# Four-bit selection rounds on bf16 place values instead of fp32 thresholds

**Trace summary.** One profiled execution on the slowest core, in us unless ns is written; L12 is line 12 of the kernel. 1 busy time (PEld: TensorE's weight loads), 2 busy tenths in 40 slices (PEclk: granted clock), 3 DMA queues, 4 the chain that ended last, 5 costly groups with the idle time before them and its releaser, 6 DMA issues.

```text
span 1777.8 us, 35623 instructions
## 1 busy us (share of the span) xinstructions
PE 1596.1 (90%) x12748; PEld 1469.1 (83%) x12748; DVE 1106.5 (62%) x2265; ACT 677.6 (38%) x1322; POOL 472.7 (27%) x441
## 2 busy tenths in 40 slices
PE   2899999997679999999999972699999999989998
PEld 0788889886279999999999972588888897979998
DVE  1464435223666776676677666887777778686751
ACT  0223333211046676676666640223131313131331
POOL 1121211100044434434434410305050413222252
PEclk7899999776589999999999985799999999999999
DMA  8667754655034444444444420111111111212210
GB/s 228 199 191 224 234 174 118 173 169 188 25 85 142 132 124 136 136 131 125 142 130 121 141 72 29 49 49 59 49 59 51 56 59 49 67 41 75 79 59 30
DMA packets 117286, 195.51 MB, mean 110 GB/s; under 512 B 16141, under 2 KB 94478, under 8 KB 113142
## 3 DMA queue, kind: packets, MB, share of 16 engines
q1 hardware_dynamic: 96134, 142.36, 25.1%
q0 software_dynamic: 21056, 51.80, 10.6%
HBM read 139.92 MB, written 54.19 MB: 109 GB/s over the span
## 4 chain that ended last, share of the span: by engine, by line
PE 76%; DVE 17%; DMA 3%; issue 2%; SPq 1%; ACT 0%; POOLq 0%; POOL 0%; DVEq 0%
PE ps L1173 15%; PE ps L1154 15%; PE ps L1250 10%; PE ps L1236 6%; PE ps L1017 6%; DVE region_b L599 3%; PE ps L1213 3%; PE ps L1041 3%; PE ps L1192 2%; DVE hidden_low L1755 2%; PE ps L1089 2%; PE ps L1027 2%; PE ps L1002 2%; PE ps L991 2%; PE ps L1062 2%
## 5 line engine op out<-in xcount | busy, mean ns | idle before, releaser
L945 POOL DMA_INDIRECT region_a<-rows_mixed,rows_of_tile_now x92 | 137.8, 1498 | 377.3 <-DVE rows_of_tile_now L1680 267.7
L960 POOL DMA_INDIRECT region_b<-rows_after_moe,rows_of_expert x80 | 97.3, 1217 | 501.5 <-DVE rows_of_expert L701 479.6
L1173 PE MATMUL ps<-tile_w_high,tile_hidden_high 128*128 128x264 f32 x736 | 212.9, 289 | 0.0
L1154 PE MATMUL ps<-tile_x_high,tile_w_high 128*128 128x256 f32 x736 | 209.4, 285 | 2.0 <-issue 2.0
L1154 PE MATMUL ps<-tile_x_low,tile_w_high 128*128 128x256 f32 x736 | 209.4, 284 | 0.0
L1154 PE MATMUL ps<-tile_x_high,tile_w_low 128*128 128x256 f32 x736 | 209.3, 284 | 0.0
L1173 PE MATMUL ps<-tile_w_low,tile_hidden_high 128*128 128x264 f32 x736 | 209.0, 284 | 0.0
L1173 PE MATMUL ps<-tile_w_high,tile_hidden_low 128*128 128x264 f32 x736 | 208.8, 284 | 0.0
L1250 PE MATMUL ps<-expert_w_high,hidden_high 128*128 128x256 f32 (+1 forms) x640 | 190.5, 298 | 0.0
L1697 DVE TENSOR_TENSOR tile_w_low<-region_a,tile_w_high 128x1024 fp32r<-128x1024 f32 x92 | 114.0, 1240 | 119.3 <-ACT tile_w_high L1381 118.9
L1250 PE MATMUL ps<-expert_w_low,hidden_high 128*128 128x256 f32 (+1 forms) x640 | 184.5, 288 | 0.0
(11 more groups left out here) (231 smaller groups left out, 3970.8 us busy)
## 6 DMA issues: line engine op xcount, KB each, us to landing
region_a<-in_moe_w SPq DMA_DIRECT2D x46, 1024.0 KB, 5.4
region_c<-in_moe_w SPq DMA_DIRECT2D x16, 1024.0 KB, 6.3
rows_after_moe<-region_a SPq DMA_DIRECT2D x46, 260.0 KB, 2.4
region_b<-stage_out SPq DMA_DIRECT2D x80, 128.0 KB, 3.0
stage_out<-region_a POOLq DMA_DIRECT2D x80, 128.0 KB, 3.4
region_a<-in_moe_w POOLq DMA_DIRECT2D x8, 1024.0 KB, 7.0
region_b<-in_moe_w SPq DMA_DIRECT2D x8, 1024.0 KB, 11.9
stage_out<-region_b SPq DMA_DIRECT2D x24, 320.0 KB
```

Of the source, the lines that this page charges most:

```text
L945: pool.indirect_dma_start(xs[:, s, :], None, rows1, bass.IndirectOffsetOnAxis(ap=idx_now[:, s:s + 1], axis=0), bounds_check=TP * GC, oob_i ...
L960: pool.indirect_dma_start(xg[0:m, q, :], None, rows2, bass.IndirectOffsetOnAxis(ap=list_i[0:m, q:q + 1], axis=0), bounds_check=NT * P - 1, ...
L1154: last = pe.matmul(ps[:, 1 + f // 2, f % 2 * TR:(f % 2 + 1) * TR], w[:, k, f * P:(f + 1) * P], x[:, k, :], start=(n == 0), stop=(n == len( ...
L1173: last = pe.matmul(ps[:, 5 + s, 0:DG], h[:, f, s * P:(s + 1) * P], w[:, f, :], start=(f + n == 0), stop=(f == KF - 1 and n == 2))
```

**Starting point.**

| what | us |
|---|---|
| median of 3 runs | 1783.94 |
| the profiled execution, its own time | 1779.8 |
| span of its profile | 1777.8 |
| TensorE busy | 1596.1 (90%) |
| VectorE busy | 1106.5 (62%) |
| chain that ended last: TensorE, VectorE | 76%, 17% |

**Task.**

```python
def _moe2_ref(x, w_gate, w1, w2):
    N, D, E, F = (9984, 256, 8, 1024)
    cap = N // E
    logits = x @ w_gate
    flat = logits.flatten()
    order = np.argsort(-flat)
    assigned = -np.ones(N, dtype=np.int64)
    counts = np.zeros(E, dtype=np.int64)
    for idx in order:
        tok, e = (int(idx) // E, int(idx) % E)
        if assigned[tok] >= 0 or counts[e] >= cap:
            continue
        assigned[tok] = e
        counts[e] += 1
        if (assigned >= 0).all():
            break
    out = np.zeros((N, D), dtype=np.float32)
    for e in range(E):
        mask = assigned == e
        h = np.maximum(x[mask] @ w1[e], 0.0)
        out[mask] = h @ w2[e]
    return out.astype(np.float32)
```

**Modification.** The keys are no longer compared in fp32. Before the search, a key is turned into an integer that sorts as the float does, and its first four bits, plus 8, are written as a bf16 "place value". Each round compares the place values with a constant bf16 table that holds 1 to 15; the table is laid out digit by digit with the tokens innermost, and so is the result `geb`. While the count runs, the next four bits are prepared as a fraction behind the place value (`ahead`); when the number of reached digits is known, it is subtracted and the rest is multiplied by 16. TensorE reads `geb` in the same order of columns as before (token column, then digit), through a rearranged view of the new layout.

```diff
-        geb = tail1(NTP * NTH // 2).bitcast(BF16).rearrange("p (c j) -> p c j", j=NTH)
+        geb = tail1(NTP * NTH // 2).bitcast(BF16).rearrange("p (j c) -> p j c", j=NTH)
+        digits = tail1(NTP * NTH // 2).bitcast(BF16).rearrange("p (j c) -> p j c", j=NTH)
...
+        key, nib, sign, ahead = posi, hii, loi, pos
+        place = scn[:, 0, 0:NT // 2].bitcast(BF16)
...
+        def select_keys(v):
+
+            link(v, v.tensor_scalar(key.bitcast(F32), best, 0.0, None, ALU.add))
+            link(v, v.tensor_scalar(sign, key, 31, 0x7FFFFFFF, ALU.arith_shift_right, ALU.bitwise_and))
+            link(v, v.tensor_tensor(key, key, sign, ALU.bitwise_xor))
+            link(v, v.tensor_scalar(nib, key, 28, None, ALU.arith_shift_right))
+            link(v, v.tensor_scalar(place, nib, 8.0, None, ALU.add))
+
         def select_compare(v, r):
 
-            if r == 0:
-                at = search[:, 0:NTH]
-            else:
-                link(v, v.tensor_tensor(th, searchi[:, r * NTH:(r + 1) * NTH], bx.to_broadcast([P, NTH]),
-                                        ALU.bitwise_xor))
-                at = th.bitcast(F32)
-            v.tensor_tensor(geb[:, 0:NT, :], bc_e(best, NTH), bc_c(at, NTH), ALU.is_ge).then_inc(s_ge, 1)
+            v.tensor_tensor(geb[:, :, 0:NT], place.unsqueeze(1).to_broadcast([P, NTH, NT]), digits[:, :, 0:NT],
+                            ALU.is_ge).then_inc(s_ge, 1)
+            if r < DIGITS - 1:
+                link(v, v.tensor_scalar(nib, key, 24 - 4 * r, 15, ALU.arith_shift_right, ALU.bitwise_and))
+                link(v, v.scalar_tensor_tensor(ahead, nib, 1.0 / 16.0, place, ALU.mult, ALU.add))
...
             v.wait_ge(s_tot, hops_after(s, r))
-            if r == 0:
-                link(v, v.tensor_scalar(bxa, ps[:, 7, 0:1], float(1 << 28), -float(1 << 31), ALU.mult, ALU.add))
-                link(v, v.tensor_scalar(bxs, bxa, 31, 0x7FFFFFFF, ALU.arith_shift_right, ALU.bitwise_and))
-                link(v, v.tensor_tensor(bx, bxa, bxs, ALU.bitwise_xor))
+            if r < DIGITS - 1:
+                link(v, v.tensor_scalar(place, ahead, ps[:, 7, 0:1], 16.0, ALU.subtract, ALU.mult))
...
-                link(v, v.tensor_scalar(jsi, ps[:, 7, 0:1], float(1 << (28 - 4 * r)), None, ALU.mult))
-                link(v, v.tensor_tensor(bx, bx, jsi, ALU.bitwise_xor))
...
-            v.tensor_scalar(geb[:, 0:NT, 0], best, bx.bitcast(F32), None, ALU.is_gt)
-            link(v, v.tensor_scalar(geb[:, 0:NT, 1], best, bx.bitcast(F32), None, ALU.is_equal))
+                v.tensor_scalar(geb[:, 0, 0:NT], place, ps[:, 7, 0:1], None, ALU.is_gt)
+                link(v, v.tensor_scalar(geb[:, 1, 0:NT], place, ps[:, 7, 0:1], None, ALU.is_equal))
...
                     last = pe.matmul(ps[SCH, 6, 0:GRP * n],
                                      ohb[:, g * GRP:(g + 1) * GRP, :].rearrange("p c e -> p (c e)"),
-                                     geb[:, g * GRP:(g + 1) * GRP, 0:n],
+                                     geb[:, 0:n, g * GRP:(g + 1) * GRP].rearrange("p j c -> p c j"),
                                      start=(g == 0), stop=(g == NTP // GRP - 1))
...
-            v.memset(geb, 0.0).then_inc(s_ini, 1)
+            v.tensor_copy(digits, iota128[:, 1:1 + NTH].unsqueeze(2).to_broadcast([P, NTH, NTP])).then_inc(s_ini, 1)
...
             select_best(v)
             select_experts(v)
+            select_keys(v)
             for r in range(DIGITS):
```

More of the change, by code:

```diff
@@ L130, in tables @@
     t["diag"] = np.repeat((p[:, None] // E) == np.arange(GRP)[None, :], NTH, axis=1) * 1.0
[L131 to L137, removed]
     t["rank8"] = np.tile(E - np.arange(E), (P, 1)) * 1.0
@@ L312, in build @@
         b0 += GC * E
-        b_vin = b0 = max(b0, E * KD * F + 2880)
+        b_vin = b0 = max(b0, E * KD * F + 3552)
         b0 += P * LP // 2 + NTP * QT // 2
-        search = carve(region_b, b0, DIGITS * NTH)
-        b0 += DIGITS * NTH
         assert b0 <= RB, b0
@@ L560, in build @@
         JS = slice(0, NTH)
-        searchi = search[:, 0:DIGITS * NTH].bitcast(I32)
         n_ch = [0]
@@ L622, in select_digit @@
             v.wait_ge(s_tot, hops_after(s, r))
-            if r == 0:
-                link(v, v.tensor_scalar(bxa, ps[:, 7, 0:1], float(1 << 28), -float(1 << 31), ALU.mult, ALU.add))
-                link(v, v.tensor_scalar(bxs, bxa, 31, 0x7FFFFFFF, ALU.arith_shift_right, ALU.bitwise_and))
-                link(v, v.tensor_tensor(bx, bxa, bxs, ALU.bitwise_xor))
-            else:
-                link(v, v.tensor_scalar(jsi, ps[:, 7, 0:1], float(1 << (28 - 4 * r)), None, ALU.mult))
-                link(v, v.tensor_tensor(bx, bx, jsi, ALU.bitwise_xor))
+            if r < DIGITS - 1:
+                link(v, v.tensor_scalar(place, ahead, ps[:, 7, 0:1], 16.0, ALU.subtract, ALU.mult))
         def select_above(v, rest=False):
             if rest:
-                link(v, v.memset(bx.bitcast(F32), LOWEST))
-            v.tensor_scalar(geb[:, 0:NT, 0], best, bx.bitcast(F32), None, ALU.is_gt)
-            link(v, v.tensor_scalar(geb[:, 0:NT, 1], best, bx.bitcast(F32), None, ALU.is_equal))
+                v.tensor_scalar(geb[:, 0, 0:NT], best, LOWEST, None, ALU.is_gt)
+                link(v, v.tensor_scalar(geb[:, 1, 0:NT], best, LOWEST, None, ALU.is_equal))
+            else:
+                v.tensor_scalar(geb[:, 0, 0:NT], place, ps[:, 7, 0:1], None, ALU.is_gt)
+                link(v, v.tensor_scalar(geb[:, 1, 0:NT], place, ps[:, 7, 0:1], None, ALU.is_equal))
             v.sem_inc(s_ge, 1)
-            link(v, v.tensor_tensor(taken, geb[:, 0:NT, 0], chc, ALU.mult))
+            link(v, v.tensor_tensor(taken, geb[:, 0, 0:NT], chc, ALU.mult))
             link(v, v.tensor_tensor(amt, am, taken, ALU.add))
@@ L649, in select_expert @@
             v.tensor_scalar(expert_i[:, :], top, -1.0, float(E), ALU.mult, ALU.add).then_inc(s_expi, 1)
-            v.scalar_tensor_tensor(member[:, 1, :], chc, top, geb[:, 0:NT, 1], ALU.is_equal, ALU.mult)
+            v.scalar_tensor_tensor(member[:, 1, :], chc, top, geb[:, 1, 0:NT], ALU.is_equal, ALU.mult)
             v.tensor_scalar(es, rank8[:, :], top, None, ALU.is_equal)
@@ L819, in _ @@
             sp.dma_start(ok[:, :], A["ok"]).then_inc(s_r1in, 16)
-            sp.dma_start(search[:, :], A["search"]).then_inc(s_r1in, 16)
             sp.dma_start(rows1[0:1, :], zeros[0:1, 0:ROW]).then_inc(s_zrow, 16)
@@ L1535, in bias_table @@
                 T = slice(0, TP)
-                v.wait_ge(s_r1in, 16 * (14 + 5))
+                v.wait_ge(s_r1in, 16 * (14 + 4))
                 link(v.tensor_copy(mf[T, 1, :], mod[T, :, 0]))
```

**After the run.** The edit cost 4.9% of the run time.

The changed kernel takes 1869.97 us (median of 4 runs, 1867.29 to 1871.89) against 1784.15 us before (4 runs, 1776.34 to 1787.87): 1.0486 times as long, 95% interval 1.0448 to 1.0524, or 86 us slower. The direction was as forecast; the size was nearly twice the forecast 42 us, and the time lies outside the range.

A forecast was written before the change was run, and what follows sets the result against it. TensorE was taken to set the pace in the networks: counts +67 us, less 19 us of waits and a few us of other idle time, is +45 us, with -1 us in the first search: 1826 us, range 1765 to 1856.

The forecast's parts named there:

- the cheaper compare and shorter steps: Each first-search round: bf16 compare about 0.87 us, 0.73 us less; fewer small steps save 0.3 us; 8 us in all.
- 19 us of waits and a few us more: Expert networks: TensorE's waits for the compare shrink by at most 19 us, plus a few us of other idle time.
- the price of a jumping column: Counting matmuls: 1.47 ns a column, +0.9 us in each of 8 lone rounds, +1.4 us in each of 48 in networks.
- The way to the other side: Whole kernel: jump costs little at the high clock, waits and first search are gained, about 1760 us; chance of faster 0.19.

**Why the prediction had the direction right and the size wrong.**

**The main cause of the 86 us is how TensorE reads the hits of the compare.** With each of the 60 moving columns 184 bytes from the last, the 23 matmuls of a count take 2.67 us, where side by side they took 1.33 us at the low clock and about 0.82 us at the high one. Changing only the order in which the columns are read, so that four neighbours come together, took the changed kernel from 1869.97 to 1762.65 us (from here on, the kernel with runs of four). Putting only the jumping layout into the kernel before, fp32 thresholds kept, took it from 1785.14 to 1892.53 us. The layout costs 107 us and the rest of the change gains 22.5 us (1785.14 to 1762.65); 107.4 - 22.5 is 85, and 86 was measured.

**Right in size, in part by luck: the cheaper compare and shorter steps.** The forecast put the bf16 compare of 1380 elements at 0.87 us (0.88 measured). The 0.637 us for 920 elements that it named would scale to 0.96 us; 0.87 us needs a fixed part in each instruction, which it left unsaid. One step in place of three was put at 0.3 us less and the key steps as hidden, and both hold: with runs of four a round of the first search takes 4.28 us instead of 5.21 us. The forecast for that search was 8 us less without the jump; 6.9 us was measured (51.7 us from its start to the listing of tokens, 58.6 us before), because turning the keys into integers takes 1.2 us that was not costed. In the networks the gain was put at 19 us of waits and a few us more, and the kernel with runs of four takes 82.0 us a network ((1606.81 - 1196.63) / 5) against 85.1 us, 18.6 us for six. But the waits did not vanish as costed: TensorE's idle time before the counts fell from 42.7 to 22.8 us, of which 17.4 us are the first search's, so in the networks from 19 to about 5 us. The other 5 us or so fit less time at the lower clock, told below.

**Wrong by size: the price of a jumping column.** The one earlier operand with a jump (44 bytes) ran at 342 ns for 184 columns. The forecast took 71 ns of that off for loading its weights and so came to 1.47 ns a column and +1.4 us a count in the networks. This is the step that failed. The count measured 116 ns a matmul (2.67 us / 23), or 1.9 ns a column with all overheads: +1.85 us. Nothing should have been taken off, as the loads run under the matmuls (PEld busy 2.41 us within the 2.67 us): 342 / 184 is 1.86 ns a column, 112 ns for 60, close to the 116 ns measured. From one matmul's start to the next the two agree to 0.01 ns: the 88 matmuls on the earlier operand, shown here from the chain of the kernel before, last 0.50 us each and start 328 ns apart, 1.78 ns a column; those of the long count start 107.5 ns apart, 1.79 ns a column.

```profile
459.92 29.06 PE ps L1129 x88
```

Over 48 counts +1.85 us is 89 us and not 67: 22 us of the miss. In the first search the count rose by 1.34 us and not 0.9 us, and with the uncosted key steps that turned the forecast -1 us into +3.8 us (62.5 us in place of 58.6 us, from its start to the listing).

**Missed: the clock in the networks.** The kernel with runs of four differs from the changed one only in the order of the read, yet a network is 16.8 us shorter in it (82.0 against 98.8 us) and the counts explain 8 x 1.85 = 14.8. The other 2.0 us fit the time at the lower clock. Windows over the changed kernel (busy times of PE, PEld, DVE, ACT, POOL, then granted clock):

```profile
1345.50:1351.70 6.20, 5.38 (x39) 4.49 (x38) 3.64 (x12) 1.34 (x4) 4.68 (x6) 1.00 0.27 97
1351.70:1357.90 6.20, 6.20 (x41) 5.71 (x40) 3.24 (x12) 1.62 (x4) 1.46 (x2) 0.91 0.16 50
1357.90:1364.10 6.20, 6.20 (x37) 5.36 (x36) 3.68 (x9) 2.50 (x4) 0.00 (x0) 0.82 0.00 0
1364.10:1370.20 6.10, 6.01 (x40) 5.18 (x38) 4.50 (x14) 2.21 (x5) 0.00 (x0) 1.00 0.00 0
```

The granted clock falls from 1.00 (2.4 GHz) to a mean of 0.91 and 0.82, so part of each stretch ran at 1.2 GHz, behind the third long count of this network; the fp32 matmuls there start 0.35 us apart instead of 0.19 us. With runs of four the same part of a network stays at 1.00. Whole networks, first two with runs of four and then two of the changed kernel:

```profile
1278.83:1361.06 82.23, 78.37 (x716) 71.68 (x717) 62.57 (x168) 23.53 (x49) 21.57 (x20) 0.98 0.19 58
1361.06:1442.07 81.01, 77.15 (x716) 70.51 (x717) 62.58 (x168) 23.53 (x49) 21.58 (x20) 1.00 0.19 59
```

```profile
1225.39:1324.38 98.99, 95.85 (x716) 87.67 (x717) 62.92 (x168) 23.50 (x49) 21.93 (x20) 0.95 0.15 48
1621.36:1719.51 98.15, 94.64 (x717) 86.46 (x717) 63.06 (x168) 23.50 (x49) 21.98 (x20) 0.97 0.15 49
```

The one network with runs of four that never lost the clock took 81.0 us, the other four 82.2 to 82.6 us. Add 14.8 us of counts to 81.0 and 95.8 us is left as the changed network at full clock, where 98.8 us was measured: 3.0 us of lost clock against 1.0 us with runs of four. The kernel before was not free of it either: its networks read 0.96 to 0.98, by a low stretch near their end, so part of the 18.6 us above is clock won back. Six times 2.0 is 12 us, the second part of the miss. What about the long counts brings the clock down was not tried, and that the clock is the whole of the 2.0 us is worked out and not shown by a run.

**The sum again.** Forecast: -1 + 67 - 22 = +44 us. Measured, with the mean of the five later networks taken for all six: +3.8 in the first search, +89 counts, +12 clock, -18.6 compare, steps and clock won back, 86 us, for 86 in the times. That it closes so well is in part chance. The two profiled executions themselves are 91.3 us apart (spans of 1777.8 and 1869.1 us; the one before was among the quicker): the first network alone is 17.1 us longer and not 13.7, and 1.9 us arose before the search.

**The way to the other side failed on its condition.** The forecast gave about 1760 us if the jump cost little at the high clock. It costs the same 2.67 us at 1.2 and at 2.4 GHz, so the penalty in the networks is larger than in the first search, where TensorE was slow anyway. But the forecast's 1760 us was a fair price for the change without the jump: 1762.65 us was measured with runs of four.

On such reads the Trainium skill, SBUF — State Buffer, Specifications (TRN2), says that memory is read in 16-byte lines, that full bandwidth needs at least two hits per line, and that each crossing to a new line pays a penalty. The traces agree that reads from ever new lines are slow: 2.67 us with every column in a line of its own, 1.33 us with four neighbours read together. On the threshold they differ, and the measurement decides: columns 8 bytes apart, two to a line, took 1.50 us at either clock, against 0.82 us for contiguous ones at the high clock. Nor did the crossings of a matmul with runs of four show in its time. An estimate that fits all three, though no run was made to test it, is 1.8 ns for each visit to a new line, under which the columns in that line pass: 60 visits and 108 ns a matmul at 184 bytes (107.5 ns measured from start to start), about 30 visits and 54 ns at 8 bytes (57 ns measured), 15 visits and 27 ns with runs of four (27 ns measured at the high clock).

**Why the jump was there at all.** With the place values kept but the hits laid out token by token, so that nothing jumps, the kernel takes 1786.5 us, as before the change: the compare goes back from 0.88 to 1.60 us, because the key then repeats along the inner dimension. The Trainium skill, VectorE: DVE Perf Modes, Mode 2×_1P, asks for a 16-bit type, a step of one and 4-byte alignment for two elements a cycle. The 1.60 and 0.88 us for the same 1380 bf16 elements agree with it on the step; alignment was not tried.

**What to carry to other kernels.**

When a producer's layout is changed to make its own instruction quick, price the consumer's read per column: here a moving operand with 184 bytes between columns cost 1.9 ns a column at both clocks, 8 bytes cost 1.1 ns, and runs of four neighbours cost nothing extra. Here only the order of the walk had to change, with the result put back in order where it is read next; that one edit was worth 107 us. Read a per-column price from a pipelined row as it stands, without taking off work that runs beneath it.

**What was not expected of the hardware.**

Fifteen jumps of 184 bytes in a matmul were free when four columns, 8 bytes in all, stood together between them (1.33 us for 23 matmuls at the low clock and 0.82 us at the high one, the same as with no jump). A jumping count took 2.67 us at a granted clock of 0.5 as well as of 1.00, so its limit is not TensorE's clock. And although TensorE had work in flight all through the long counts, the clock fell for the fp32 matmuls behind one of them, in a network that lost about 2 us more than with short counts.
